# Softmax sums, first weight split and first expert bank moved in a block-attention and mixture-of-experts kernel

### Which function is being tuned?

```python
def _attn_ref(q, k, v):                       # 4 batches, 8 heads, 576 tokens, 64 per head
    scores = scale * np.matmul(q, k.transpose(0, 1, 3, 2))
    scores = np.where(mask, scores, -1000000000.0)      # causal by blocks of 64
    scores = scores - np.max(scores, axis=-1, keepdims=True)
    attn = np.exp(scores)
    attn = attn / (np.sum(attn, axis=-1, keepdims=True) + 1e-09)
    return np.matmul(attn, v).astype(np.float32)

def _moe_ref(x, domain_probs, w1, w2):        # N 2304, D 512, E 4, F 1024
    p = domain_probs / (domain_probs.sum(-1, keepdims=True) + 1e-09)
    for e in range(E):
        h = np.maximum(x @ w1[e], 0.0)
        out += p[:, e:e + 1] * (h @ w2[e])
    return out.astype(np.float32)

x = np.ascontiguousarray(attn_out.transpose(0, 2, 1, 3)).reshape(B * S, H * D)
```

### Which lines change?

GpSimd takes over two pieces of work: the add of the constant to the softmax sums, behind its split of v in each pass, and the split of the first expert weights, behind the last such add. In the last pass it scales the last chunk before it widens the inverse. The first group of the first expert product writes bank 1 in place of bank 3; its waits and its place between the attention's products change. ScalarE and VectorE take some work of the last pass in another order. The first three weight loads are issued three pairs before the last. The transposes at the start are 22 in place of 28.

```diff
@@ -15,6 +15,7 @@
 BLOCK = 64
 BANK = 512
 MASKED = -float(2 ** 30)
+EPS = 1e-9
 
 
 def block_attention_moe(nc, qk, v, gates, w1, w2, out):
@@ -160,6 +161,8 @@
         INV_BANK = 7
         LAST = 2
         UP_BANK = 3
+
+        FIRST_UP_BANK = 1
 
         PRODUCTS = ((1, A11, B11), (2, A12, B21), (7, S3, T3), (4, A22, T4), (5, S1, T1), (6, S2, T2), (3, S4, B22))
         FIRST_PART = 4
@@ -288,6 +291,9 @@
 
             return min(max(s - STAGES, 0), STAGES * (BLOCKS - 2))
 
+        def up_bank(s, g):
+            return FIRST_UP_BANK if s == 0 and g == 0 else UP_BANK
+
         def place_in(p):
             return [n for n, _, _ in PRODUCTS].index(p) + 1
 
@@ -382,15 +388,16 @@
                 if p + 1 < PAIRS:
                     load_qk(p + 1)
                 load_v(p)
+                if p == PAIRS - 3:
+                    load_w1(0)
+                    load_w1(1)
+                    load_w2(0)
                 if p == 3:
                     sp.wait_ge(gate_step, GATE_STEPS)
                     sp.dma_start(gates_d.rearrange("e (p t) -> p e t", p=P), gate_own[:, :, :]).then_inc(gates_kept, 16)
                 if p == 4:
                     sp.wait_ge(gates_kept, 16)
                     load_gates(0)
-            load_w1(0)
-            load_w1(1)
-            load_w2(0)
             for s in range(STEPS):
                 b, i = s // STAGES, s % STAGES
                 if s > 0:
@@ -448,6 +455,13 @@
                                                    v_split[r][:, h, :, own].bitcast(F32), ALU.subtract)
                 last.then_inc(v_ready, 1)
 
+            def add_eps(p):
+                pool.wait_ge(exp_done, EXPS * (p + 1))
+
+                wait(pool, inv_ready, p)
+                nc.gpsimd.tensor_scalar(sum_eps[:, :, :], prob_sum[:, :, :], EPS, 1.0, ALU.add,
+                                        ALU.mult).then_inc(eps_added, 1)
+
             def scale_tail(p):
                 pool.wait_ge(inv_ready, p + 1)
                 nc.gpsimd.tensor_scalar(probs[FULL][:, 0, 0:S], probs[FULL][:, 0, 0:S], inv_sum[:, FULL, 0:1], 1.0,
@@ -464,21 +478,35 @@
                 nc.gpsimd.tensor_tensor(x_lo[:, x_cols(p)], x_sum[:, p % 2, :], x_hi[:, x_cols(p)].bitcast(F32),
                                         ALU.subtract).then_inc(x_ready, 1)
 
+            def split_first_w1():
+                pool.wait_ge(w1_loaded[0], 16)
+                nc.gpsimd.tensor_scalar(w1_hi[0][:, :, :], w1_raw[0][:, :, :], 1.0, 1.0, ALU.mult,
+                                        ALU.mult).then_inc(w1_hi_done, 1)
+                pool.wait_ge(w1_hi_done, 1)
+                nc.gpsimd.tensor_tensor(w1_lo[0][:, :, :], w1_raw[0][:, :, :], w1_hi[0][:, :, :].bitcast(F32),
+                                        ALU.subtract).then_inc(w1_ready, 1)
+
             def clear_zeros(r):
                 if r == 1:
                     pool.wait_ge(x_done[LAST], PAIRS)
                 nc.gpsimd.memset(w2_hi[r][:, ZERO, :].bitcast(F32), 0.0).then_inc(zeros_ready, 1)
 
             for t in range(PAIRS + 1):
+                if 0 < t < PAIRS:
+                    widen_inverse(t - 1)
                 if t > 0:
+                    scale_tail(t - 1)
+                if t == PAIRS:
                     widen_inverse(t - 1)
-                    scale_tail(t - 1)
                 if t > 2:
                     x_lo_of(t - 3)
                 if t + 1 < PAIRS:
                     split_qk(t + 1)
                 if t < PAIRS:
                     split_v(t)
+                    add_eps(t)
+                if t == PAIRS - 1:
+                    split_first_w1()
             for p in (PAIRS - 2, PAIRS - 1):
                 x_lo_of(p)
             for r in range(2):
@@ -575,8 +603,6 @@
                 now, before = t < PAIRS, t > 0
                 if now:
                     exp(t, 0)
-                else:
-                    w1_hi_of(1)
                 if before:
                     transposed_hi(t - 1, 3, 0)
                 if now:
@@ -587,14 +613,18 @@
                     x_hi_of(t - 3)
                 if now:
                     exp(t, 1, (1,))
-                if before:
+                if before and now:
                     transposed_hi(t - 1, 4, 0)
                     transposed_hi(t - 1, 4, 1)
+                if before:
                     move_output(0, t - 1, 0)
                 if now:
                     exp(t, 2)
                 if before:
                     move_output(0, t - 1, 1)
+                if not now:
+                    transposed_hi(t - 1, 4, 0)
+                    transposed_hi(t - 1, 4, 1)
                 if now:
                     transposed_hi(t, 0, 0)
                     transposed_hi(t, 0, 1)
@@ -603,6 +633,7 @@
                     transposed_hi(t, 1, 1)
                 else:
                     w2_hi_of(0)
+                    w1_hi_of(1)
                 if before:
                     move_output(1, t - 1, 0)
                 if now:
@@ -614,11 +645,9 @@
                     move_output(2, t - 1, 1)
                 if now:
                     transposed_hi(t, 2, 1)
-                if t == PAIRS - 1:
-                    w1_hi_of(0)
-            x_hi_of(PAIRS - 2)
             sums_hi_of(0)
             h_hi_of(0, 1)
+            x_hi_of(PAIRS - 2)
             x_hi_of(PAIRS - 1)
 
             for s in range(STEPS):
@@ -651,10 +680,6 @@
                     nc.vector.reduce_max(neg_max[:, c, 0:1], scores_of(p, c, 0), AX.XY,
                                          negate=True).then_inc(max_ready, 1)
 
-            def add_eps(p):
-                dve.wait_ge(exp_done, EXPS * (p + 1))
-                nc.vector.tensor_scalar_add(sum_eps[:, :, :], prob_sum[:, :, :], 1e-9).then_inc(eps_added, 1)
-
             def inverse(p):
                 dve.wait_ge(eps_added, p + 1)
 
@@ -730,7 +755,7 @@
                     dve.wait_ge(gate_step, e - 1)
                     nc.vector.tensor_tensor(gate_sum[:, :], gate_sum[:, :], gate_raw[:, e, :], ALU.add).then_inc(gate_step, 1)
                 dve.wait_ge(gate_step, E - 1)
-                nc.vector.tensor_scalar_add(gate_sum[:, :], gate_sum[:, :], 1e-9).then_inc(gate_step, 1)
+                nc.vector.tensor_scalar_add(gate_sum[:, :], gate_sum[:, :], EPS).then_inc(gate_step, 1)
                 dve.wait_ge(gate_step, E)
                 nc.vector.reciprocal(gate_inv[:, :], gate_sum[:, :]).then_inc(gate_step, 1)
                 dve.wait_ge(gate_step, E + 1)
@@ -754,7 +779,7 @@
                 else:
                     dst = h_sum[r][:, A12:A22 + 1, 0:half]
                 dve.wait_ge(up_done, 2 * s + g + 1)
-                nc.vector.scalar_tensor_tensor(dst, banks[:, UP_BANK, 0:size].rearrange("p (n t) -> p n t", n=2), 0.0,
+                nc.vector.scalar_tensor_tensor(dst, banks[:, up_bank(s, g), 0:size].rearrange("p (n t) -> p n t", n=2), 0.0,
                                                gate[b % 2][:, e, 0:size].rearrange("p (n t) -> p n t", n=2),
                                                ALU.max, ALU.mult).then_inc(h_out, 1)
 
@@ -832,8 +857,6 @@
                     transposed_lo(t - 1, 2, 1)
                 if now:
                     row_max(t, 1)
-                else:
-                    w1_lo_of(1)
                 if earlier:
                     add_output(2, t - 2, 1)
                 if before:
@@ -857,6 +880,9 @@
                     transposed_lo(t, 0, 0)
                 if before:
                     add_output(0, t - 1, 1)
+                if not now:
+                    transposed_lo(t - 1, 4, 0)
+                    transposed_lo(t - 1, 4, 1)
                 if now:
                     transposed_lo(t, 0, 1)
                     row_max(t, 4)
@@ -867,13 +893,11 @@
                 if before:
                     add_output(1, t - 1, 0)
                 if now:
-                    add_eps(t)
                     inverse(t)
                     transposed_lo(t, 2, 0)
                 if t == 0:
                     own_gates()
-                if t == PAIRS - 1:
-                    w1_lo_of(0)
+            w1_lo_of(1)
             hidden(0, 1)
             add_output(2, PAIRS - 1, 1)
             scale_output(PAIRS - 1)
@@ -997,7 +1021,7 @@
                 r = s % 2
                 x = slice(c * N + at, c * N + at + size)
                 for i, (a, b) in enumerate(((w1_hi, x_lo), (w1_lo, x_hi), (w1_hi, x_hi))):
-                    last = nc.tensor.matmul(banks[:, UP_BANK, 0:size], a[r][:, g, c * P:(c + 1) * P], b[:, x],
+                    last = nc.tensor.matmul(banks[:, up_bank(s, g), 0:size], a[r][:, g, c * P:(c + 1) * P], b[:, x],
                                             start=c == 0 and i == 0, stop=c == KC - 1 and i == 2)
                 return last
 
@@ -1005,11 +1029,10 @@
                 if parts[0] == 0:
                     if g == 0:
                         pe.wait_ge(w1_ready, 1)
-                        pe.wait_ge(exp_done, EXPS * PAIRS)
```

(24 more changed lines are left out.)

### What does the profiler show before the change?

The page is one execution under the profiler, slowest core; times in us unless marked ns, Lnnn a source line. Parts: engine busy times, 40 slices in busy tenths (PEclk is TensorE's granted clock), DMA queues, the critical chain, the costliest instruction groups (busy, mean ns, idle before and its releaser), DMA issues.

```text
span 1001.0 us, 15760 instructions
## 1 busy us (share of the span) xinstructions
PE 970.4 (97%) x6060; PEld 848.8 (85%) x6060; DVE 723.7 (72%) x1188; ACT 492.4 (49%) x930; POOL 161.5 (16%) x199
## 2 busy tenths in 40 slices
PE   6999999979999999999999999999999999999997
PEld 5878888867888888899999899999989999998886
DVE  5899999967767766676666766666676666677664
ACT  4899999954434334334343344343334343343443
POOL 7488888720000000000000000000000000000000
PEclk9999999999999999999999999999999999999999
DMA  3242222317556557866666666566567566556553
GB/s 103 79 120 78 77 78 77 116 43 252 178 193 218 170 193 237 284 192 219 181 211 208 211 236 220 179 211 207 188 218 239 179 211 208 189 190 199 181 179 117
DMA packets 71003, 176.75 MB, mean 177 GB/s; under 512 B 27024, under 2 KB 27536, under 8 KB 70928
## 3 DMA queue, kind: packets, MB, share of 16 engines
q1 hardware_dynamic: 70928, 175.73, 54.9%
HBM read 154.18 MB, written 21.53 MB: 176 GB/s over the span
## 4 chain that ended last, share of the span: by engine, by line
PE 79%; ACT 8%; DVE 8%; issue 4%; DMA 1%; POOL 0%; DVEq 0%; ACTq 0%; POOLq 0%
PE banks L1000 38%; PE banks L1135 24%; PE banks L1100 12%; ACT probs L501 5%; DVE pT_lo L668 2%; ACT x_moved L512 2%; PE banks L960 2%; ACT pT_hi L507 1%; DVE neg_max L648 1%; PE banks L981 1%; DMA w_raw<-w 1%; DVE sum_eps L656 1%; PE banks L941 1%; DVE x_sum L686 1%; DVE h_lo L788 1%
## 5 line engine op out<-in xcount | busy, mean ns | idle before, releaser
L548 ACT CAST h_hi<-h_sum 128x512 fp32r<-128x512 f32 (+2 forms) x208 | 132.5, 637 | 299.6 <-DVE h_sum L757 194.1
L1000 PE MATMUL banks<-x_lo,w_hi 128*128 128x512 f32 (+1 forms) x640 | 238.1, 372 | 10.3 <-DVE h_sum L757 6.9
L1000 PE MATMUL banks<-x_hi,w_lo 128*128 128x512 f32 (+1 forms) x640 | 236.7, 370 | 0.0
L1000 PE MATMUL banks<-x_hi,w_hi 128*128 128x512 f32 (+1 forms) x640 | 235.6, 368 | 0.0
L757 DVE SCALAR_TENSOR_TENSOR h_sum<-banks,gate 128x512 f32<-128x512 f32 (+1 forms) x160 | 102.0, 637 | 165.3 <-PE banks L1000 164.9
L1135 PE MATMUL banks<-w_hi,h_lo 128*128 128x256 f32 (+1 forms) x672 | 192.2, 286 | 0.3 <-DVE w_lo L704 0.3
L1135 PE MATMUL banks<-w_hi,h_hi 128*128 128x256 f32 x672 | 190.1, 283 | 0.0
L1135 PE MATMUL banks<-w_lo,h_hi 128*128 128x256 f32 x672 | 190.1, 283 | 0.0
L788 DVE TENSOR_TENSOR h_lo<-h_sum,h_hi 128x512 fp32r<-128x512 f32 (+2 forms) x208 | 140.6, 714 | 35.9 <-ACT h_hi L548 30.5
L1000 PEld LDWEIGHTS banks<-x_lo,w_hi 128*128 128x128 f32 x640 | 120.8, 189 | 32.9 <-DVE h_sum L757 7.9
L1000 PEld LDWEIGHTS banks<-x_hi,w_hi 128*128 128x128 f32 x640 | 120.7, 189 | 20.8
(11 more groups left out here) (89 smaller groups left out, 1372.5 us busy)
## 6 DMA issues: line engine op xcount, KB each, us to landing
w_raw<-w SPq DMA_DIRECT2D x160, 512.0 KB, 3.7
w_hi<-sums_d SPq DMA_DIRECT2D x48, 512.0 KB, 5.6
w_lo<-sums_d SPq DMA_DIRECT2D x48, 512.0 KB, 6.6
qk_raw<-qk SPq DMA_DIRECT2D x15, 608.0 KB, 3.8
sums_d<-w_hi SPq DMA_DIRECT2D x16, 512.0 KB, 4.3
sums_d<-w_lo SPq DMA_DIRECT2D x16, 512.0 KB, 5.1
v_raw<-v SPq DMA_DIRECT2D x32, 160.0 KB, 2.9
gate<-gates_d SPq DMA_DIRECT2D x16, 256.0 KB, 6.3
```

Of the source, the lines that this page charges most:

```text
L548: nc.scalar.copy(h_hi[r][:, first:end, 0:half], h_sum[r][:, first:end, 0:half]).then_inc(h_hi_done, 1)
L1000: last = nc.tensor.matmul(banks[:, UP_BANK, 0:size], a[r][:, g, c * P:(c + 1) * P], b[:, x], start=c == 0 and i == 0, stop=c == KC - 1 and ...
```

### What were the times without the change?

| | |
|---|---|
| median of 3 runs | 1004.38 us (1004.13 to 1004.7) |
| profiled execution, its own time | 1002.79 us |
| its span in the profile | 1001.0 us |
| PE busy | 970.4 us (97%) |
| DVE busy | 723.7 us (72%) |
| ACT busy | 492.4 us (49%) |
| POOL busy | 161.5 us (16%) |
| last add of the constant starts | 200.9 us |

### What did the forecast say?

The prediction took a ring through GpSimd's queue to bound attention pairs at about 13.0 us, from 12.07. It summed 11.4 - 1.5 - 1.2 - 2, about +6.7 us, to 1011 us, range 1003 to 1019.

### Faster or slower?

Run time went up by 1.3%.

The changed kernel takes 1017.62 us (median of 4 runs, 1016.89 to 1018.95), the kernel before 1004.54 us beside it: a ratio of 1.0132, 95% interval 1.0118 to 1.0146, so 13 us slower.

A forecast was written before the change was run, and what follows sets the result against it.

The forecast's parts named there:

- The ring: Attention pairs: inverse, widening, GpSimd's round, split of v, add, reciprocal need about 13.0 us, 0.95 more; +11.4 over 12 passes.
- the widening: In the attention ring: GpSimd's widening starts 1.75 us after an inverse, waiting for TensorE's spread behind VectorE's work.
- the deductions: Gains taken off the ring's +11.4 us: 1.5 for three shorter periods, 1.2 at the start, 2 at the turn.
- Start and early pairs: Start: dropping 6 of 28 transposes gives -1.2 us; two early periods, shorter on GpSimd, may gain 0.5 each.
- Last pair: End of attention: the last period is shorter on GpSimd and may gain 0.5 us.
- Turn to the experts: After attention: the own bank removes the 1.52 us wait for h_sum and a smaller later one, -2 us.
- the 3.39 us wait: Turn to the experts: TensorE's wait stays, as GpSimd's weight split follows the last add and ends near 204.6.
- The strongest way to the other side: Attention: GpSimd runs ahead, 15 pairs save about 0.6 us each, about 992 us with start and turn; faster 0.14.

### Why the prediction had the sign and the cause, and half the size

The forecast was 6.7 us more, 1011 us. The kernel took 1017.62 us against 1004.54 before, 13.1 us more.

The main cause: the add of the constant, put on GpSimd behind its split of v, joins the work of VectorE, ScalarE and GpSimd into one ring that is longer than a pair of heads took before, 13.18 us in place of 12.07. VectorE's reciprocal of the sums, one for each pair, waits for the add, and the add for the split of v. GpSimd comes to that split only at the end of a round which waits for ScalarE's high part of x; ScalarE makes this behind exponentials that wait for a maximum, and VectorE takes that maximum behind the reciprocal of the pair before. With only the add moved the kernel took 1018.9 us against 1003.71 before, the whole loss; with the add alone put back on VectorE it took 999.14. With the add on GpSimd but ahead of the split of v it took 1002.52. So it is neither the engine nor the handover, but the place in the queue.

**The ring was right, and a little too small.** The forecast summed it from a reciprocal's end to GpSimd's widening of the inverse sums (1.75 us), from there to the end of the next split of v (10.87), the add (0.15) and the reciprocal (0.22): about 13.0 us, and over 12 pairs 11.4 us more. The trace has 13.18 us: 1.75 as forecast, then 10.89 to the end of the split of v, and 0.54 from there to the reciprocal's end, where the forecast had 0.37. The 0.17 lies in the add (0.20, where 0.15 was an estimate) and the two handovers, which the forecast left out. Between the third and the fifteenth reciprocal the loss is 13.38 us, 2.0 more than forecast. The forecast also named one joint of the ring wrongly, the widening: GpSimd's low part of x, which comes behind it, waits 0.56 us more for ScalarE's high part, and the chain of waits that ended last goes through ScalarE. The sum came out nearly right because the 10.87 us were measured with this wait in them.

**The step that failed is the deductions: 4.7 us of gains were forecast, and the stages that should bring them lost 1.3 us.** The spans of the two profiled executions lie 14.7 us apart, 8.0 us more than the forecast of 6.7; this is 6.0 of the 8.0, and the ring has the other 2.0. The profiles show that the gains did not come; losses of this size are within what single executions differ by.

- Start and early pairs: the forecast took off 1.2 us for six transposes and 0.5 for each of two pairs. The third reciprocal came 1.02 us later than before. TensorE did begin 0.86 us earlier (6.54 in place of 7.40), but the first add waited for GpSimd's split of v, which ended at 15.67, and the first reciprocal came 0.13 us later. GpSimd had its first q and k at 8.11 us in this profile and at 6.59 in that of the kernel before; in the profiles of the four test kernels it was 6.6 to 7.9 us, so this load differs from profile to profile. The other 0.89 us lie between the first and the second reciprocal. There VectorE's small gate operations took 4.57 us in place of 2.88, with GpSimd busy beside them both times; why they differ is not shown. Between the second and the third reciprocal nothing changed (11.72 us both times). With the add back on VectorE the third reciprocal came 0.39 us earlier than before; no profile shows more from the start.
- Last pair: forecast 0.5 less, measured 0.09 more. GpSimd was free, yet the pair ran at 11.57 us, after 11.48 before.
- Turn to the experts: forecast 2 us less, measured 0.21 more. A bank of its own for the first group of the first expert product did remove the second group's wait of 1.52 us. But the first group came 3.57 us behind the last reciprocal, where it was 3.39. Behind its wait of 3.67 us TensorE ran at a granted clock of 0.50, the 1.2 GHz level, from 219 to 223 us; before, behind the wait of 3.39 us, it was at 0.50 from 205 to 207 us and at 0.71 to 209. A later product then waited 1.77 us in place of 0.56, where the forecast had counted on less waiting: an operation of VectorE ahead of it, the low part of the summed weights, took 2.44 us in place of 1.21 beside GpSimd.

**The turn did have a gain, and the add's place on GpSimd hid it.** The forecast said that GpSimd's split of the first expert weights follows the last add and that the 3.39 us wait for them stays. That held (3.67 us), but it is a matter of the queue: GpSimd idled for 3.53 us ahead of the last add, and the split takes 1.05 and 2.35 us. With the add alone put back on VectorE the first product did not wait, and the stage behind the last reciprocal was 3.51 us shorter than before the change. With the split moved ahead of the last add, and nothing else, the kernel took 1012.91 us in place of 1017.62, and that stage was 6.03 us shorter. So the add's place cost twice: once in each pair, once for what stood behind it.

**The strongest way to the other side** (GpSimd runs ahead, the add is never late, 0.6 us less per pair) did not come in the changed kernel. It came, at half that size, when the add stood ahead of the split: 11.78 us for a pair in place of 12.07.

What stays open: what the own bank, the new order of the last pass and the early weight loads each bring at the turn was not tried apart, nor whether the six transposes cost anything by themselves. The windows of the kernel after show the granted clock at 0.50 from 10 to 12 us, where it was 1.00 before (columns: stretch and its length; busy us and instructions of PE, PEld, DVE, ACT, POOL; granted clock; DMA share; GB/s):

```profile
10.00:12.00 2.00, 2.00 (x11) 0.97 (x7) 1.23 (x2) 1.43 (x6) 2.00 (x3) 0.50 0.00 1
```

With the add back on VectorE and the same 22 transposes it stayed at 1.00 there, and with only the add moved and 28 transposes it fell to 0.50 from 12 to 14 us. So the number of transposes did not decide it in these profiles.

### What carries over to other kernels?

Before a small operation on a critical chain goes to an engine with time to spare, look at what stands ahead of it in that engine's queue and at what releases that work: if the chain itself releases it, sum the ring, and the larger of the two rounds is the new period. Idle time of an engine is of use only where it lies; here GpSimd had it ahead of the last exponential and behind the split, and swapping two calls was worth 15 us. What stands behind a waiting operation waits with it: move ready work, such as the weight split, ahead of the wait.

### What did the runs show of the hardware?

In the kernel before, VectorE's add on 128x10 elements lasts 0.17 us where GpSimd is idle (the last one, at 200.92) and 0.77 beside GpSimd's split of v (at 164.67); its end there, 165.44, comes just behind that of GpSimd's first split operation (0.86 us from 164.54). The same shows in larger work. In the kernel after, the low part of the summed weights, which VectorE began at 239.12 beside GpSimd's second low part of x (x_lo), took 2.44 us, where it took 1.21 before, and ended 1.07 us behind that x_lo. GpSimd's two x_lo took 4.20 us together, where one alone takes 1.42. In these rows it is the operation that began second that took longer: VectorE's low part at 236.13 began ahead of the first x_lo and took 1.22 us. The 2.44 us lie on the chain that ended last, just ahead of the product that waited 1.77 us, so this slowed the turn. The timeline of the kernel after has them side by side:

```profile
236.13 1.22 DVE L729 TENSOR_TENSOR w_lo<-w_raw,w_hi 128x1024 fp32r<-128x1024 f32 x1
236.29 4.20 POOL L478 TENSOR_TENSOR x_lo<-x_sum,x_hi 128x576 fp32r<-128x576 f32 x2 [8.14 <-ACT x_hi L545]
...
239.12 2.44 DVE L748 TENSOR_TENSOR w_lo<-w_raw,w_hi 128x1024 fp32r<-128x1024 f32 x1
```

The same operation in the kernel before:

```profile
224.65 1.21 DVE L723 TENSOR_TENSOR w_lo<-w_raw,w_hi 128x1024 fp32r<-128x1024 f32 x1
```

The Trainium skill, GPSIMD Engine Reference, section 1 (Specifications), says that GpSimd shares its SBUF interfaces with VectorE and that they contend with VectorE's instructions that have two SBUF inputs or run in a two-port mode. The 2.44 us agree, since that operation reads two tensors in SBUF. The add on 128x10 elements reads one; whether it ran in such a mode no run here shows.
